# Rows for the next logits take a DRAM round trip and VectorE's block transpose, not TensorE's transpose

**Profile.** The page is one execution under the profiler, slowest core; times in us unless marked ns, Lnnn a source line. Parts: engine busy times, 40 slices in busy tenths (PEclk is TensorE's granted clock), DMA queues, the critical chain, the costliest instruction groups (busy, mean ns, idle before and its releaser), DMA issues.

```text
span 1485.0 us, 29128 instructions
## 1 busy us (share of the span) xinstructions
PE 1436.9 (97%) x10305; PEld 1325.9 (89%) x10306; DVE 830.8 (56%) x1694; ACT 540.4 (36%) x798; POOL 187.9 (13%) x169
## 2 busy tenths in 40 slices
PE   7999999999998899999999999997999999999996
PEld 6999999999998798989889988987988889989995
DVE  5677777777774646454556546346345355254432
ACT  3444445445464323323344424223133133133210
POOL 1001101001024401010101011013111111110100
PEclk9999999999998899999999999998999999999998
DMA  3353234243231614414225414116144243135111
GB/s 105 91 190 113 79 114 139 67 129 116 77 96 48 219 51 150 156 39 156 95 87 162 142 45 143 43 43 214 50 154 157 69 174 118 57 135 168 57 30 35
DMA packets 128184, 160.14 MB, mean 108 GB/s; under 512 B 54028, under 2 KB 101132, under 8 KB 119952
## 3 DMA queue, kind: packets, MB, share of 16 engines
q1 hardware_dynamic: 116560, 126.11, 27.6%
q0 software_dynamic: 11440, 33.25, 5.8%
q10 hardware_dynamic: 144, 0.28, 0.1%
HBM read 120.95 MB, written 43.70 MB: 111 GB/s over the span
## 4 chain that ended last, share of the span: by engine, by line
PE 92%; DVE 2%; DMA 1%; SPq 1%; issue 1%; POOL 1%; ACT 1%; DVEq 0%; POOLq 0%; ACTq 0%
PE ps L1179 10%; PE ps L1267 10%; PE ps L1269 9%; PE ps L1268 9%; PE ps L1281 9%; PE ps L1282 9%; PE ps L1283 9%; PE ps L1149 7%; PE ps L1121 3%; PE ps L1122 2%; PE ps L1123 2%; PE ps L1245 2%; PE ps L1135 2%; PE ps L1238 1%; PE ps L1165 1%
## 5 line engine op out<-in xcount | busy, mean ns | idle before, releaser
L1267 PE MATMUL ps<-xT_hi,w_hi 128*128 128x256 f32 x1184 | 342.0, 289 | 12.8 <-DVE xT_lo L1002 12.1
L1268 PE MATMUL ps<-xT_hi,w_lo 128*128 128x256 f32 x1184 | 336.7, 284 | 0.0
L1269 PE MATMUL ps<-xT_lo,w_hi 128*128 128x256 f32 x1184 | 336.7, 284 | 0.0
L653 ACT ACTIVATE hT_hi<-ps 128x512 fp32r<-128x512 f32 x148 | 88.5, 598 | 518.2 <-PE ps L1269 518.2
L1014 DVE SCALAR_TENSOR_TENSOR hT_lo<-ps,hT_hi 128x512 fp32r<-128x512 f32 x148 | 102.1, 690 | 272.3 <-ACT hT_hi L653 266.7
L1267 PEld LDWEIGHTS ps<-xT_hi,w_hi 128*128 128x128 f32 x1184 | 228.7, 193 | 17.1 <-issue 12.3
L1281 PE MATMUL ps<-w_hi,hT_hi 128*128 128x512 f32 x592 | 232.4, 393 | 0.0
L1282 PE MATMUL ps<-w_lo,hT_hi 128*128 128x512 f32 x592 | 230.7, 390 | 0.0
L1283 PE MATMUL ps<-w_hi,hT_lo 128*128 128x512 f32 x592 | 230.3, 389 | 0.0
L1268 PEld LDWEIGHTS ps<-xT_hi,w_lo 128*128 128x128 f32 x1184 | 228.8, 193 | 0.8
L1269 PEld LDWEIGHTS ps<-xT_lo,w_hi 128*128 128x128 f32 x1184 | 228.6, 193 | 0.0
(11 more groups left out here) (180 smaller groups left out, 2036.2 us busy)
## 6 DMA issues: line engine op xcount, KB each, us to landing
w_raw<-w SPq DMA_DIRECT2D x64, 1024.0 KB, 6.7
qk<-qk_in SPq DMA_DIRECT2D x64, 320.0 KB, 4.0
xs<-routed SPq DMA_DIRECT2D x156, 128.0 KB, 3.1
vv<-v_in SPq DMA_DIRECT2D x32, 256.0 KB, 3.2
routed<-nobody_row SPq DMA_DIRECT2D x20, 264.0 KB, 3.6
v_last<-v_last_in SPq DMA_DIRECT2D x32, 64.0 KB, 2.8
xs<-routed SPq DMA_DIRECT2D x24, 64.0 KB, 3.3
out<-ys,id_i POOLq DMA_INDIRECT x44
```

The lines of the kernel that those rows point to most:

```text
L1267: t_.matmul(o, hi[:, k, cols], xT_hi[:, k, 0:w * P], start=(k == 0), stop=False)
L1268: t_.matmul(o, lo[:, k, cols], xT_hi[:, k, 0:w * P], start=False, stop=False)
L1269: last = t_.matmul(o, hi[:, k, cols], xT_lo[:, k, 0:w * P], start=False, stop=(k == KT - 1))
```

**Old kernel.**

| what | value |
|---|---|
| time, median of 3 runs | 1484.47 us (1483.07 to 1485.65) |
| profiled execution: time, span | 1486.69 us, 1485.0 us |
| granted TensorE clock, mean share of full speed | 0.982 |
| TensorE matmul (PE) busy | 1436.9 us, 97% |
| VectorE (DVE) busy | 830.8 us, 56% |
| ScalarE (ACT) busy | 540.4 us, 36% |
| share of the chain that ended last: PE | 92% |
| PE's waits from 500 to 1001 us (first expert layer) | 1.1 us in all |
| transposes of `ys` on PE (L1238) | 168: 8 in each of 20 units, 8 at the layer's end |
| units of one tile among those 20 (16 transposes of `h_sb`, 8 per unit, 500 to 1001 us) | 2 |
| units that split the next expert's weights (32 splits of DVE L869, 4 per unit, less the unit ahead of the loop) | 7 |
| PE start of the two-tile unit of the rows below, and of the next product after its four first quarters | 565.40 us, 579.56 us |
| step from matmul to matmul in that unit: first product, second product | 0.12 us, 0.227 us |
| the 16 logit matmuls in that unit | 574.92 to about 576.8 us |
| DMA issue of that unit's next rows (`xs_meta`, then `xs` x4) | 568.07 us; 568.64 to 570.57 us |

**Task.**

```python
def _moe2_ref(x, w_gate, w1, w2) -> np.ndarray:
    N, D = x.shape
    E = w_gate.shape[1]
    logits = x @ w_gate
    expert_idx = np.argmax(logits, axis=1)
    logits_shift = logits - logits.max(-1, keepdims=True)
    probs = np.exp(logits_shift)
    probs /= probs.sum(-1, keepdims=True) + 1e-09
    gate_w = probs[np.arange(N), expert_idx]
    out = np.zeros((N, D), dtype=np.float32)
    for e in range(E):
        mask = expert_idx == e
        if not mask.any():
            continue
        xe = x[mask]
        h = np.maximum(xe @ w1[e], 0.0)
        ye = h @ w2[e]
        out[mask] = gate_w[mask, None] * ye
    return out.astype(np.float32)
```

**Change tried.** In the loop's units of the first layer the eight transposes and the two copies out of PSUM are gone. SyncE writes `ys` to a DRAM buffer `y_rows` (`write_y`, ahead of the loads of the next rows), waits for that write behind those loads, and reads it back in four quarters of 32 partitions (`read_y`). VectorE turns the two tiles with its 32x32 block transpose (`y_T`, two instructions); the gate weights are stored a second time in the row order that this leaves (`wg2_blocks`). TensorE's logits move from behind the third quarter of the first product to the middle of the second product of tile 0, the ranks to the middle of that of tile 1; VectorE takes the logits after the next rows are split, and finishes the places behind the first eviction. The rows of the last unit keep the old way.

```diff
--- before.py
+++ after.py
@@ buffers @@
+    y_rows = nc.dram_tensor("y_rows", [2 * P, DM], F32, kind="Internal").ap()
...
-        yT = sb("yT", [P, 2, KT, P])
+        yb = sb("yb", [P, 2 * NQ, DM // NQ])
+        yb_t = sb("yb_t", [P, 2 * NQ, DM // NQ])
+        yT = yb_t[:, :, :].rearrange("p (t k) c -> p t k c", t=2)
@@ -407,16 +414,34 @@
                     load_piece(sp, c, l * E + 1, 1)
                 sp.wait_ge(s_plan[l], 1)
                 sp.wait_ge(s_gate[l], 2)
+                if l == 0:
+                    sp.sem_inc(s_yb, 1)
 
                 def other_fills(par, pair, u0, l=l):
                     if par == 1:
                         sp.wait_ge(s_fill[l], 16 * (E - 1))
 
+                def write_y(u):
+
+                    wait_alone(sp, s_yb, u * (NQ * 16) - (NQ * 16 - 1))
+                    sp.dma_start(y_rows.rearrange("(t p) d -> p t d", p=P), ys[:, :, 0:DM]).then_inc(s_ywrite, 16)
+
+                def read_y(u):
+
+                    wait_alone(sp, s_ywrite, u * 16)
+                    for q in range(NQ):
+                        sp.dma_start(yb[q * Q:(q + 1) * Q, :, :],
+                                     y_rows[:, q * P:(q + 1) * P].rearrange("(a t) d -> t a d", t=Q)).then_inc(s_yb, 16)
+
                 def load_rows(w, par, pair, u, j, u0, l=l):
 
                     row = sp.value_load(rows_i[0:1, bass.ds(pair * 2 + par, 1)], min_val=0, max_val=(E - 1) * CAP)
                     wait_alone(sp, s_xsfree[l], u)
+                    if l == 0:
+                        write_y(u)
                     load_blocks(row + j * (2 * P), w, l)
+                    if l == 0:
+                        read_y(u)
                     if w == 2:
                         with sp.If(j < 1):
                             refill(par, pair, u0, l)
@@ -445,7 +470,11 @@
 
                 n = all_units(sp, l)
                 sp.wait_ge(s_xsfree[l], n)
+                if l == 0:
+                    write_y(n)
                 load_blocks(0, 2, l)
+                if l == 0:
+                    read_y(n)
                 wait_alone(sp, s_xs[l], (n + 1) * (XS_DMAS * 16))
 
 
@@ -657,11 +686,12 @@
                     act.wait_ge(s_sub2, u)
                     a.activation(expd[:, 0:2, :], shifted[:, 0:2, :], ACT.Exp).then_inc(s_expd2, 1)
 
-                def yT_copy(u, t):
-                    act.wait_ge(s_yT, u * 2 + (t - 1))
+                def yT_copy(t):
+                    act.wait_ge(s_yT, t + 1)
                     a.activation(yT[:, t, :, :].rearrange("p k t -> p (k t)"), ps_YT, ACT.Copy).then_inc(s_yTsb, 1)
 
                 def send_copy(u):
+                    act.wait_ge(s_ys[0], u * 2)
                     act.wait_ge(s_sent2, u * 32 - 16)
                     a.activation(ys_out[:, :, 0:SC], ys[:, :, 0:SC], ACT.Copy).then_inc(s_ysout, 1)
 
@@ -677,40 +707,32 @@
 
                 def single(par, pair, u, l=l):
                     relu(u, 0)
-                    if l == 0:
-                        yT_copy(u, 0)
                     hT_hi_half(u, 0)
-                    if l == 0:
-                        yT_copy(u, 1)
                     relu(u, 1)
                     if l == 0:
                         send_copy(u)
                     hT_hi_half(u, 1)
+                    xT_hi_part(u + 1, 0)
+                    xT_hi_part(u + 1, 1)
                     if l == 0:
                         route_exp(u)
-                    xT_hi_part(u + 1, 0)
-                    xT_hi_part(u + 1, 1)
 
                 def unit(w, par, pair, u, j, u0, l=l):
                     if w == 1:
                         return single(par, pair, u)
                     hT_hi_part(u, 0, w)
-                    if routes(l, u):
-                        yT_copy(u, 0)
                     hT_hi_part(u, 1, w)
-                    if routes(l, u):
-                        yT_copy(u, 1)
                     split_next(w, l, par, pair, j, 0)
                     hT_hi_part(u, 2, w)
                     if routes(l, u):
                         send_copy(u)
                     split_next(w, l, par, pair, j, 1)
                     hT_hi_part(u, 3, w)
-                    if routes(l, u):
-                        route_exp(u)
                     split_next(w, l, par, pair, j, 2)
                     xT_hi_part(u + 1, 0)
                     xT_hi_part(u + 1, 1)
+                    if routes(l, u):
+                        route_exp(u)
                     split_next(w, l, par, pair, j, 3)
 
                 xT_hi_part(0, 0)
@@ -719,8 +741,8 @@
                 expert_loops(act, l, unit)
                 if l == 0:
                     n = all_units(act, l)
-                    yT_copy(n, 0)
-                    yT_copy(n, 1)
+                    yT_copy(0)
+                    yT_copy(1)
                     send_copy(n)
                     route_exp(n)
 
@@ -1009,6 +1031,13 @@
                     v_.transpose(xs_t[:, half, :].rearrange("p a d -> p (a d)"),
                                  xs[:, half, :].rearrange("p a d -> p (a d)")).then_inc(s_T[l], 1)
 
+                def y_T(u, t):
+                    if t == 0:
+                        dve.wait_ge(s_yb, u * (NQ * 16) + (NQ * 16 + 1))
+                    half = slice(t * NQ, (t + 1) * NQ)
+                    v_.transpose(yT[:, t, :, :].rearrange("p k (a c) -> p k a c", c=Q),
+                                 yb[:, half, :].rearrange("p a (k r) -> p k a r", r=Q)).then_inc(s_ybT, 1)
+
                 def hT_lo_part(u, q, w, l=l):
                     dve.wait_ge(s_HThi[l], u * 4 + (q + 1))
                     v_.scalar_tensor_tensor(hT_lo[:, 2 * q:2 * q + 2, 0:w * P], h_block(q, w), 0.0,
@@ -1017,6 +1046,8 @@
                 def evict(u, t, w, l=l):
                     if t == 0:
                         dve.wait_ge(s_xsfree[l], u + 1)
+                        if l == 0:
+                            dve.wait_ge(s_ywrite, u * 16 + 16)
                         if isinstance(u, int):
                             pass
                         elif l == 0:
@@ -1045,19 +1076,22 @@
                 def single(par, pair, u, l=l):
                     hT_lo_half(u, 0)
                     if l == 0:
-                        take_logits(u)
-                        choose_next(u)
+                        y_T(u, 0)
+                        y_T(u, 1)
                     hT_lo_half(u, 1)
                     rows_T(u + 1, 0)
                     rows_T(u + 1, 1)
                     xT_lo_part(u + 1, 0)
                     xT_lo_part(u + 1, 1)
                     if l == 0:
-                        route_b_next(u)
+                        take_logits(u)
+                        choose_next(u)
                     evict(u, 0, 1)
                     evict(u, 1, 1)
                     dve.wait_ge(s_ys[l], u * 2 + 2)
                     take_meta(u + 1)
+                    if l == 0:
+                        route_b_next(u)
 
                 def unit(w, par, pair, u, j, u0, l=l):
                     if w == 1:
@@ -1066,19 +1100,22 @@
                     hT_lo_part(u, 1, w)
                     split_next(w, l, par, pair, j, 0)
                     hT_lo_part(u, 2, w)
-                    if routes(l, u):
-                        take_logits(u)
-                        choose_next(u)
                     split_next(w, l, par, pair, j, 1)
                     hT_lo_part(u, 3, w)
+                    if routes(l, u):
+                        y_T(u, 0)
+                        y_T(u, 1)
                     rows_T(u + 1, 0)
                     rows_T(u + 1, 1)
                     split_next(w, l, par, pair, j, 2)
                     xT_lo_part(u + 1, 0)
+                    xT_lo_part(u + 1, 1)
+                    if routes(l, u):
+                        take_logits(u)
+                        choose_next(u)
+                    evict(u, 0, w)
                     if routes(l, u):
                         route_b_next(u)
-                    evict(u, 0, w)
-                    xT_lo_part(u + 1, 1)
                     split_next(w, l, par, pair, j, 3)
                     evict(u, 1, w)
                     dve.wait_ge(s_ys[l], u * 2 + 2)
@@ -1230,16 +1267,25 @@
             ranks(B - 1)
 
             for l in range(2):
-                def next_T(u, t):
+                def last_T(u, t):
                     pe.wait_ge(s_ys[0], u * 2 + (t - 1))
                     if t == 1:
-                        pe.wait_ge(s_yTsb, u * 2 - 1)
+                        pe.wait_ge(s_yTsb, 1)
                     for k in range(KT):
                         last = t_.transpose(ps_YT[:, k * P:(k + 1) * P], ys[:, t, k * P:(k + 1) * P], ident[:, :])
                     last.then_inc(s_yT, 1)
 
                 def next_logits(u):
-                    pe.wait_ge(s_yTsb, u * 2)
+                    pe.wait_ge(s_ybT, u * 2)
+                    for t in range(2):
+                        for k in range(KT):
```

(52 more changed lines are left out.)

**Estimate beforehand.** The prediction took TensorE to bound the kernel in the first expert layer; -17.6 + 18 + 2 + 10 + 1 = +13 us, and it named 1496 us, range 1480 to 1508 us.

**After the run.** The kernel now needs 2.8% more time.

The changed kernel takes 1527.49 us (median; 1520.97 to 1532.12) against 1484.91 us before: ratio 1.0285, 95% interval 1.0244 to 1.0326, so 2.9% slower. The profiled execution is the shortest of the four, 1520.97 us with a span of 1519.3 us.

A forecast was written before the change was run, and what follows sets the result against it.

The forecast's parts named there:

- The transposes cost TensorE 0.88 us a unit, 17.6 us in all: First expert layer: one tile's four transposes cost TensorE 0.44 us, a unit 0.88 us; removing them in 20 units gains 17.6 us.
- a short wait: In the 11 plain units TensorE was to wait some 0.2 us each, 2 us in all.
- In the seven units that split the next expert's weights TensorE waits 2.6 us each, 18 us: At the logits: TensorE arrives at 579.6 us, the operand is there at 582.2 us; seven such units lose 18 us.
- The reason given: In weight-splitting units VectorE's second split (2.29 us) and low part (0.7 us) precede its two transposes (1.3 us).
- In the two units of one tile it loses 5 us each, 10 us: Transposes precede the second half's low part, needed some 9 us after the start; rows come at 11 to 13 us.
- The 1 us put down for the layer's end: At the end of the first expert layer the last places come later, a loss of 1 us.
- The sum, +13 us: Whole kernel: -17.6 transposes, +18 splitting units, +2 plain units, +10 units of one tile, +1 layer's end; slower, chance 0.68.
- the forecast's 2 us for the plain units: The 11 plain units of the first expert layer: TensorE waits some 0.2 us in each, 2 us in all.

**Why the prediction was wrong.**

The change took 1527.49 us against 1484.91; 1496 us was forecast, between 1480 and 1508. **The main cause: TensorE, which had waited for nothing in this layer, now waits in nine units for VectorE, which turns the rows too late (24.8 us), and with each of these waits its granted clock falls to half for a while (some 24.2 us more). Together that is some 49 us, against 18 us that the removed transposes give.** The forecast had the waits and missed the clock.

- *The transposes cost TensorE 0.88 us a unit, 17.6 us in all, and a plain two-tile unit loses 0.2 us of it to a short wait.* The size is consistent with the trace: a two-tile unit in which TensorE does not wait takes 24.61 us where it took 25.28, 0.67 us less. The short wait is not there; a part of the difference is that the sixteen logit matmuls cost more at their new place (1.81 against 1.70 us in one unit of each kernel).
- *In the seven units that split the next expert's weights TensorE waits 2.6 us each, 18 us.* Right: 17.6 us, 1.95 to 3.07 us each. The reason given, VectorE's weight split and low part of the hidden rows ahead of the transposes, holds for most of it: in four of the seven units VectorE was free first and stood another 0.2 to 1.0 us for the rows, 2.5 us in all. The rows were late there because SyncE issues their write right behind two weight loads of 1 MB; the write took 8.0 to 9.0 us in these units and under 4 in all others.
- *In the two units of one tile it loses 5 us each, 10 us.* The wait was 7.2 us in all; the mechanism was the one forecast, the transposes ahead of the second low part on VectorE and the rows not there (VectorE stood 5.6 and 4.8 us). That step was right in kind and somewhat too large. The 1 us put down for the layer's end did not show: the first and the last unit with the layer's end took 1.9 us less than before.
- *The sum, +13 us.* (Put on 1484.5 us it makes 1498 us; the 1496 us named is a little under it.) This is the step that failed. It let TensorE run on at full speed after a wait and put the clock at nothing. In the trace the granted clock of the loop fell from 1.00 to 0.95; behind a wait of 2.73 us and the sixteen narrow (8-column) logit matmuls, a step of the second product took 0.43 us in place of 0.23 for some 3.4 us. The nine units' lengths times one less their clock make 24.2 us, an estimate. Told by the waits, about half belongs to each kind: seven stretches of 3.4 us at half clock in the units that split weights, and two of 10.2 and 13.7 us that begin at the waits of the units of one tile. The levels are the two that the Trainium skill names in "TensorE: Matmul & The Clock Gate", Part 1, where the default state is the throttled one and activity releases it. The trace agrees as to the levels, with 1.00 in the loop before and 0.53 in 3 us behind that wait.
- *A small term that the forecast did not count.* At six changes of expert TensorE stands 0.2 to 0.9 us, 3.4 us in all, for nothing that the profile shows; before, it stood at none. The ranks, moved to within 2.7 us of the unit's end, may be the reason; that was not tried by itself. With the units of one tile put back, ranks included, the stands behind these two units (0.9 and 0.7 us) were gone; with the other units' ranks moved still later the total stayed at 3.2 us.

With these terms, and the forecast's 2 us for the plain units, the account closes on the profiled executions: -17.6 + 17.6 + 7.2 + 2 + 24.2 + 3.4 = +36.8 us, and the layer's units are 36.7 us longer. That it meets to the tenth is chance: group by group of units it misses by up to 2 us either way. The median grew by 6 us more, since the profiled execution was the shortest; the others were granted clocks of 0.963 to 0.967 over the span where it had 0.971. That is 6 to 13 us more by the same product, and they took 5 to 11 us longer; where in the span it falls is not known.

That standing idle brings the clock down was tried: with otherwise useless matmuls put where TensorE waits, 125 in all, nothing came earlier and the kernel was still 15 us faster (1512.2 us), with the clock back at 0.99 in the loop. The waits were tried by place: with the logits 2.7 us later, and the ranks 2 us later, the units that split weights fell from 204.6 to 179.0 us and the kernel to 1503.24 us; with the units of one tile put back as well it took 1483.92 us, the time before (ratio 1.0004, 0.999 to 1.0017). The DRAM traffic is not the cause: added alone to the kernel before it cost 0.13% (1486.3 us).

Even without the loss no gain is left: of the 17.6 us little comes out. In the kernel with both parts moved, five of the seven units that split weights still wait (up to 1.6 us each, one of them with a drop of the clock behind it), and the seven are 3.4 us longer than before. The ten other two-tile units are 5.1 us shorter, half a microsecond each; those ahead of a change of expert take 24.7 to 25.3 us, where the others take 24.5 to 24.6. And the units of one tile have their transposes back.

**What to carry to other kernels.**

Where one engine bounds a stage without waiting, a change that frees some of its time but makes it depend on another engine's or a DMA's result has to be costed by when that result is there in the worst unit, not in the usual one: here the units that also load and split weights. For TensorE a new wait in a busy stretch is to be booked with the clock that may fall with it: here nine waits of 2 to 4 us, 24.8 us in all, cost about as much again. Here moving the consumer by 2.7 us in program order took 24 of the 42 us away with the transport unchanged, so look at the place of use before the transport.

**What the runs showed of the hardware.**

- With a wait of 2 to 4 us in a stretch in which TensorE was otherwise busy, the granted clock fell to half in all nine cases, behind the wait or, in one of them, while it lasted. The half-clock stretch was 3.4 us long in seven cases and 10.2 and 13.7 us in the two units of one tile; before the change there was none in the loop.
- Length alone does not say whether the clock falls. With the useless matmuls in place two waits of 0.25 and 0.22 us, shortly ahead of the narrow logit matmuls, still had a drop behind them, while 2.55 us of standing at the start of a unit, behind full-width work, had none (1.00 from 925 to 953 us). With the logits moved later one drop came with 0.08 us of standing ahead of them; with the units of one tile put back as well, waits of 1.4 and 1.6 us had none. So the short drops may have to do with the narrow matmuls beside the wait; that was not tried.
- A write's completion depends on what was issued ahead of it: the 512 KB of `y_rows` took 2.9 to 3.9 us from issue to completion in fourteen units, and 8.0 to 9.0 us in the seven in which two weight loads of 1 MB stood right ahead of it, where it completed 1.4 to 2.1 us after the second of them.
